# Linear attention ahead of two MoE layers: numerators computed by query, normalised there, and transposed back

### What does this kernel compute?

```python
def phi(x):                                   # x: 8 x 8 x 576 x 64, w_phi: 64 x 128
    proj = np.einsum('bhsd,df->bhsf', x, w_phi)
    proj = proj - np.max(np.abs(proj), axis=-1, keepdims=True)
    return np.concatenate([np.exp(proj), np.exp(-proj)], axis=-1)
q_p, k_p = phi(q), phi(k)
kv = np.einsum('bhsf,bhsd->bhfd', k_p, v)
z = np.sum(k_p, axis=2)
num = np.einsum('bhsf,bhfd->bhsd', q_p, kv)
den = np.einsum('bhsf,bhf->bhs', q_p, z)[..., None] + 1e-06
attn = num / den                              # 64 heads, 576 queries, 64 columns
x = attn.transpose(0, 2, 1, 3).reshape(4608, 512)
h = x @ moe_w_in                              # 512 x 2048
x2 = (h * np.cos(h)) @ moe_w_out              # 2048 x 512
# then a layer of 8 experts, each row to its best one: relu(x2 @ w1[e]) @ w2[e], 512 x 1024 x 512
```

### What was edited?

The 65 columns of a head's key-value sums (64 of numerators, one of the denominator) are kept without repeating the last. The numerators are computed with the exponentials of the queries as the stationary operand, 64 queries at a time, in the two column halves of the array: 40 matmuls with 65 columns at the end of a step, into two banks. In the next step VectorE adds 1e-6 to the 10 denominators of a partition, takes 10 reciprocals, and multiplies in one instruction, after the first chunk's maxima and before the second's. TensorE transposes the 5 tiles of x back, after its transposes of the second chunk of q, and ScalarE copies them out for the store. On TensorE the key-value sums now follow these transposes.

```diff
-            kvs = [room[:, 2 * SEQ:2 * SEQ + 4 * P].rearrange("p (g w) -> p g w", w=P),
-                   sb("kvs1", [P, 4, P])]
+            VW = DH + 1
+            GROUPS = (SEQ + P - 1) // P
+            kvs = [room[:, 2 * SEQ:2 * SEQ + 4 * VW].rearrange("p (g w) -> p g w", w=VW),
+                   sb("kvs1", [P, 4, VW])]
-            rden = [sb(f"rden{i}", [P, SEQ // 2]) for i in range(2)]
+            rden = sb("rden", [P, 2, GROUPS])
+            x_tok = sb("x_tok", [P, GROUPS, P])
...
-            ps_num, ps_den = pb("ps_num"), pb("ps_den")
+            ps_num = a.enter_context(nc.psum_tensor("ps_num", [P, 2, 512], F32))
+            num_rows = ps_num[:, :, 0:GROUPS * VW].rearrange("p h (g w) -> p h g w", w=VW)
+            x_turned = ps_num[:, :, :].rearrange("p h w -> p (h w)")
...
                         for s in range(2):
-                            at = (2 * h + s) * P
+                            at = (2 * h + s) * VW
                             for x in range(SPLIT):
-                                for half in (slice(0, P // 2), slice(P // 2, P)):
-                                    ins = nc.tensor.matmul(ps_kv[half, at:at + DH + 1],
+                                for half in (slice(0, DH), slice(DH, P)):
...
+
+                        if not mid:
                             return
-                        j, jpar = (m, mpar) if c == 0 else (m - 1, par)
-                        if c == 0:
-
-                            pe.wait_ge(qexp_done, NC * (j + 1))
-                            pe.wait_ge(kv_copied, j + 1)
-                        for bank, cols, free in ((ps_den, slice(DH, P), den_done), (ps_num, slice(0, DH), xo_done)):
-
-                            wait(pe, free, 2 * j + c)
-                            for s in range(2):
-                                for h in range(2):
-                                    at = h * SEQ + c * HS
-                                    ins = nc.tensor.matmul(bank[h * DH:(h + 1) * DH, 0:HS], kvs[jpar][:, 2 * h + s, cols],
-                                                           eq[jpar][:, s, at:at + HS], start=(s == 0), stop=(s == 1))
-                            ins.then_inc(num_done, 1)
+
+                        pe.wait_ge(qexp_done, NC * (m + 1))
+                        pe.wait_ge(kv_copied, m + 1)
+                        wait(pe, xo_done, m)
+                        for h in range(2):
+                            for g in range(GROUPS):
+                                for s in range(2):
+                                    for u in range(2):
+                                        at = h * SEQ + min(g * P + u * DH, SEQ - DH)
+                                        ins = nc.tensor.matmul(num_rows[u * DH:(u + 1) * DH, h, g, :],
+                                                               eq[mpar][:, s, at:at + DH], kvs[mpar][:, 2 * h + s, :],
+                                                               start=(s == 0), stop=(s == 1))
+                        ins.then_inc(num_done, 1)
+
+                    def transpose_x():
+
+                        if not last:
+                            return
+                        pe.wait_ge(x_tok_done, m)
+                        for g in range(GROUPS):
+                            ins = nc.tensor.transpose(x_turned[:, g * P:(g + 1) * P], x_tok[:, g, :], ident[:, :])
+                        ins.then_inc(xT_done, 1)
 
                     if part != "end":
-                        key_values(0)
+                        transpose_q(0)
                         project(0)
                         project(1)
-                        transpose_q(0)
-                        numerators(1)
                         transpose_q(1)
+                        transpose_x()
+                        key_values(0)
+                        transpose_q(2)
                         key_values(1)
-                        transpose_q(2)
                         project(2)
                     if part != "begin":
-                        numerators(0)
+                        numerators()
 
                 pipeline(pe, step)
                 return step
...
-                    def denominators(c):
-
-                        if not (mid, last)[c]:
+                    def copy_x():
+
+                        if not last:
                             return
-                        j = m if c == 0 else m - 1
-                        act.wait_ge(num_done, 4 * j + 2 * c + 1)
-
-                        wait(act, xo_done, 2 * (j - 1) + c + 1)
-                        nc.scalar.activation(rden[c][:, :], ps_den[:, 0:HS], ACT.Copy, bias=1e-6).then_inc(den_done, 1)
+                        on, par_was = before(pair, 2)
+                        act.wait_ge(xT_done, m)
+
+                        wait(act, xo_stored[par_was], 16 * on)
+                        nc.scalar.activation(xo[par_was][:, :], x_turned[:, 0:SEQ], ACT.Copy).then_inc(xo_done, 1)
...
                         exp_k(pair_before, 2)
                         exp_q(0)
-                        denominators(1)
                         between()
                         exp_q(1)
                         exp_k(now, 0)
+                        copy_x()
                         exp_q(2)
                         exp_k(now, 1)
-                    if part != "begin":
-                        denominators(0)
...
-                        wait(dve, num_done, 4 * (m - 1))
-                        sums = ps_kv[:, :].rearrange("p (g w) -> p g w", w=P)
-                        nc.vector.tensor_copy(kvs[mpar][:, :, 0:DH], sums[:, :, 0:DH])
-                        nc.vector.tensor_copy(kvs[mpar][:, :, DH:P],
-                                              sums[:, :, DH:DH + 1].to_broadcast([P, 4, DH])).then_inc(kv_copied, 1)
-
-                    def normalise(c, between=lambda: None):
-                        if not (mid, last)[c]:
-                            between()
+                        wait(dve, num_done, m - 1)
+                        nc.vector.tensor_copy(kvs[mpar].rearrange("p g w -> p (g w)"),
+                                              ps_kv[:, 0:4 * VW]).then_inc(kv_copied, 1)
+
+                    def normalise():
+                        if not last:
                             return
-                        j, (jn, jpar) = (m, mp) if c == 0 else (m - 1, (n - 1, par))
-                        dve.wait_ge(den_done, 2 * j + c + 1)
-                        nc.vector.reciprocal(rden[c][:, :], rden[c][:, :]).then_inc(rden_done, 1)
-                        dve.wait_ge(rden_done, 2 * j + c + 1)
-                        if c == 0:
-
-                            wait(dve, xo_stored[jpar], 16 * jn)
-                        between()
-                        dve.wait_ge(num_done, 4 * j + 2 * c + 2)
-                        nc.vector.tensor_tensor(xo[jpar][:, c * HS:(c + 1) * HS], ps_num[:, 0:HS],
-                                                rden[c][:, :], ALU.mult).then_inc(xo_done, 1)
+
+                        dve.wait_ge(num_done, m)
+                        nc.vector.tensor_scalar(rden[:, :, :], num_rows[:, :, :, DH], 1e-6, None, ALU.add).then_inc(den_done, 1)
+                        dve.wait_ge(den_done, m)
+                        nc.vector.reciprocal(rden[:, :, :], rden[:, :, :]).then_inc(rden_done, 1)
+                        dve.wait_ge(rden_done, m)
+                        wait(dve, xT_done, m - 1)
+                        nc.vector.tensor_tensor(x_tok[:, :, :].rearrange("p g (h d) -> p h g d", d=DH),
+                                                num_rows[:, :, :, 0:DH],
+                                                rden[:, :, :].unsqueeze(3).to_broadcast([P, 2, GROUPS, DH]),
+                                                ALU.mult).then_inc(x_tok_done, 1)
 
                     if part != "end":
                         subtract_max(0)
+                        normalise()
                         subtract_max(1)
-                        normalise(1, between=copy_kv)
+                        copy_kv()
                         subtract_max(2)
-                    if part != "begin":
-                        normalise(0)
...
                             if first and f == 0:
-                                step(LAST, False, True, True, part="end")
-                            if first and f == 1:
                                 step(BEYOND, False, False, True)
```

More of the change, by code:

```diff
@@ L211, in attention_then_two_moe_layers @@
             rden_done = sem("rden_done")
+            x_tok_done = sem("x_tok_done")
+            xT_done = sem("xT_done")
             xo_done = sem("xo_done")
@@ L215, in attention_then_two_moe_layers @@
             NC = TILES // CT
-            HS = SEQ // 2
             SPLIT = SLOTS // 2
@@ L311, in step @@
                         on, par_was = before(pair, 2)
-                        pool.wait_ge(xo_done, 2 * (i - 1))
+                        pool.wait_ge(xo_done, i - 1)
```

(53 more changed lines are left out.)

### What did one profiled run look like?

The page is one execution under the profiler, slowest core; times in us unless marked ns, Lnnn a source line. Parts: engine busy times, 40 slices in busy tenths (PEclk is TensorE's granted clock), DMA queues, the critical chain, the costliest instruction groups (busy, mean ns, idle before and its releaser), DMA issues. The chain is left out here.

```text
span 1717.3 us, 33677 instructions
## 1 busy us (share of the span) xinstructions
PE 1656.7 (96%) x11139; PEld 1341.5 (78%) x11140; DVE 1116.0 (65%) x1966; ACT 726.1 (42%) x1680; POOL 456.3 (27%) x580
## 2 busy tenths in 40 slices
PE   7999999999999999999999999999899999999996
PEld 5666666667888888888888888888788888888885
DVE  5888888878777777777787777777523333333332
ACT  5776677664454444444444444433211111111111
POOL 2222222234232323333232323210221212121211
PEclk9999999999999999999999999999899999999999
DMA  4444444435453535353444435342351133116600
GB/s 168 169 149 148 166 168 158 144 125 190 174 190 134 187 135 193 134 187 138 156 172 158 168 136 190 123 135 74 113 196 37 45 140 138 37 44 232 238 30 18
DMA packets 82860, 241.97 MB, mean 141 GB/s; under 512 B 16065, under 2 KB 16450, under 8 KB 77392
## 3 DMA queue, kind: packets, MB, share of 16 engines
q1 hardware_dynamic: 72400, 212.29, 35.0%
q0 software_dynamic: 10368, 28.53, 4.9%
HBM read 144.28 MB, written 98.65 MB: 141 GB/s over the span
## 5 line engine op out<-in xcount | busy, mean ns | idle before, releaser
L933 PE MATMUL ps_y<-weights,g_hi 128*128 128x512 f32 x1152 | 355.4, 390 | 3.6 <-DVE g_lo L1219 3.6
L816 POOL TENSOR_TENSOR e_split<-e_split 128x512 fp32r<-128x512 f32 x128 | 165.0, 1289 | 447.9 <-ACT e_split L1049 447.9
L933 PEld LDWEIGHTS ps_y<-weights,g_hi 128*128 128x128 f32 x1152 | 215.7, 188 | 50.6 <-DVE g_lo L1219 6.1
L1043 ACT ACTIVATE angle<-angle,half_pi 128x512 f32<-128x512 f32 x144 | 104.4, 725 | 300.2 <-DVE angle L1239 300.2
L933 PE MATMUL ps_y<-weights,g_lo 128*128 128x512 f32 x576 | 224.3, 389 | 0.0
L917 PE MATMUL ps_h<-x_hi,weights 128*128 128x512 f32 x640 | 213.1, 394 | 0.2 <-issue 0.2
L1532 PE MATMUL ps_out<-weights,t_hi 128*128 (+1 forms) x624 | 196.6, 396 | 2.0 <-DVE t_lo L1717 2.0
L917 PE MATMUL ps_h<-x_odd,weights 128*128 128x512 f32 x768 | 187.5, 393 | 0.0
L1516 PE MATMUL ps_hid<-weights,r_hi 128*128 (+1 forms) x624 | 172.0, 398 | 1.9 <-DVE r_lo L1688 1.5
L1227 DVE TENSOR_SCALAR turns<-turns 128x512 f32<-128x512 f32 x144 | 73.5, 510 | 141.3 <-ACT turns L1027 137.7
L917 PEld LDWEIGHTS ps_h<-x_odd,weights 128*128 128x128 f32 x768 | 142.3, 188 | 29.2 <-issue 0.2
(11 more groups left out here) (221 smaller groups left out, 3105.9 us busy)
## 6 DMA issues: line engine op xcount, KB each, us to landing
expert_weights_split<-e_split SPq DMA_DIRECT2D x128, 512.0 KB, 2.7
weights<-expert_weights_split SPq DMA_DIRECT2D x40, 1024.0 KB, 6.4
e_split<-in_moe_w SPq DMA_DIRECT2D x128, 256.0 KB, 2.7
vv<-in_v_pad SPq DMA_DIRECT2D x32, 640.0 KB, 3.9
place<-in_qk_t SPq DMA_DIRECT2D x16, 576.0 KB, 4.6
qk<-in_qk_t SPq DMA_DIRECT2D x16, 576.0 KB, 4.4
x_transposed<-room POOLq DMA_DIRECT2D x32, 288.0 KB, 4.3
x_rows<-place SPq DMA_DIRECT2D x9, 1024.0 KB, 5.1
```

Of the source, the lines that this page charges most:

```text
L816: nc.gpsimd.tensor_tensor(e_split[f % 2][:, 1, :], e_split[f % 2][:, 1, :].bitcast(F32), e_split[f % 2][:, 0, :].bitcast(F32), ALU.subtrac ...
L933: ins = nc.tensor.matmul(ps_y[j][:, :], x, wout_s[:, f, s, :], start=(f == 0 and n == 0), stop=(f == FT - 1 and n == 2))
L1043: nc.scalar.activation(angle[f % 2][:, :], angle[f % 2][:, :], ACT.Sin, bias=half_pi[:, 0:1], scale=-1.0).then_inc(cos_done, 1)
```

### How long did it take before?

| what | before |
|---|---|
| time, median of 3 runs (range) | 1719.63 us (1718.74 to 1719.84) |
| the profiled execution | 1718.96 us, span 1717.3 us |
| TensorE busy | 1656.7 us, 96% |
| VectorE busy | 1116.0 us, 65% |
| ScalarE busy | 726.1 us, 42% |
| 200 to 300 us: TensorE, VectorE, ScalarE busy | 92.76, 87.67, 71.28 us |
| 200 to 300 us: granted TensorE clock | 1.00 |
| 200 to 330 us: reciprocals (two in a step) | 23, mean 1948 ns |
| VectorE's maxima of k, of q, and the subtraction (128x384) | 552, 547, 557 ns |
| attention stage, first to last reciprocal beside the cosine layer | ends at about 389 us |

### What was predicted before the run?

TensorE was taken to set the attention step: 11.3 us less 1.5 us freed plus a 2.1 us stall gives 11.9 us, 18 us more over 31 steps, less about 1 us of drain: 1736 us, 8 in 10 between 1718 and 1749.

### Did it help?

New time over old: 1.0204, so slower.

The changed kernel takes 1753.35 us (median of 3 runs, 1753.32 to 1757.54), against 1719.63 us before: 33.7 us slower, ratio 1.0204 with a 95% interval of 1.0184 to 1.0224. The profiled execution took 1757.54 us, the longest of the three, at a mean clock of 0.972 (the other two 0.974); the rows and counts of the changed kernel are of this one.

The account below looks back on a forecast made before the run.

Parts of the forecast that it names:

- the forecast's mechanism: Attention stage: TensorE stalls 2.1 us at the transposes of x; a step grows 0.6 us, 18 us over 31 steps.
- That TensorE, not VectorE, sets the stage: Attention stage: TensorE, busy 92.8 of 100 us, sets the 11.3 us step; VectorE's relief alone buys little.
- That TensorE would stand at the transposes of x: Middle of TensorE's step: normalising takes 4.6 us from the numerators' end, against 2.5 us of other work; stall 2.1 us.
- That the new work on TensorE is a little less: TensorE's step: 4.1 us go, 2.6 us of matmuls and 0.8 us of transposes come; 9.8 us a step without stall.
- That the drain beside the cosine layer gives back about 1 us: End of the attention stage: the drain beside the next stage gives back about 1 us.
- That the stall costs only itself: Attention step: a stall of 2.1 us makes a step of 11.9 us, 0.6 us longer.
- The way to a faster kernel: Attention step: quicker small operations and product, better-overlapping numerators; stall about 1 us, step 10.9 us, about 1707 us; faster 0.19.

### Why was the prediction wrong?

The main cause of the 33.7 us: TensorE idles for 1.75 to 1.86 us in each step, waiting until VectorE has normalised behind the first chunk's maxima, and shortly behind that wait its clock drops to half in 20 of 29 steps, which makes the next 1.8 us of TensorE's work take 3.1 us (156.57 to 159.64 in the trace, where 169.54 to 171.34 is the same work at full clock). With the wait filled by useless transposes, and the hand-over no earlier, the kernel took 1725.44 us: 27.9 us of the loss is the clock. With VectorE normalising first there was neither wait nor fall, and the kernel took 1663.41 us, 56.8 us faster than the kernel before, measured beside it at 1720.21 us.

That the kernel came out slower, as forecast, rests only in part on the forecast's mechanism: without the fall of the clock the kernel with the filled wait was 5.4 us slower than the kernel before (1720.03 us beside it), where 16.4 us were forecast.

- **That TensorE, not VectorE, sets the stage: right.** VectorE's work fell from 87.67 to 49.78 us in 100 us, and the stage became longer. With normalising first TensorE was busy in 100.00 of 100 us.
- **That TensorE would stand at the transposes of x: right.** The stall was put at 2.1 us, the sum of 0.5 (transposes of q), 0.97, 1.5, 0.6, 0.84 and 0.2 us, less 2.5 us of other work. The trace shows waits of 1.75 and 1.86 us; by the steps it is 2.0 us, 11.5 us of a step without a fall less the 9.50 us of one without a wait. The new product took 0.82 us for the estimated 0.84, the two small operations 0.44 us from the first one's start to the product's (154.55 to 154.99) for the estimated 0.6.
- **That the new work on TensorE is a little less: right, but mis-sized.** The sum had 9.8 us for a step without a stall; with VectorE normalising first it was 9.50 us. The numerators took 2.5 us (2.6 expected), the five transposes 0.6 us (0.8 expected); the 1.02 us for each of the four bank groups that went was read from the trace. Over 31 steps 0.3 us is 9 us, and the 0.1 us by which the stall was shorter another 3 us: with these sizes the mechanism that was priced gives about 1724 us rather than 1736 us, and the kernel with the filled wait, which has the same hand-over and no fall of the clock, took 1725.44 us.
- **That the drain beside the cosine layer gives back about 1 us: not seen.** From that layer's first matmul to the end the traces show 1343.4 us, against 1341.7 us before.
- **That the stall costs only itself: this step failed.** "A stall of 2.1 us makes a step of 11.9 us" has no term for a slower clock. The sum took the durations of rows at a clock of 1.00 and set them behind a new idle stretch; in the rows of the kernel before, TensorE's longest wait was 0.8 us. Behind that stretch, in a step with a fall, the granted clock showed 0.53 and 0.50, the first half of the key-value sums 2.31 instead of 1.39 us and the transposes of q behind them 0.90 instead of 0.55 us. The steps came to 12.56 us on average where 11.9 us was forecast, and the time of 1753.35 us lies beyond the range's upper end of 1749 us.
- **The way to a faster kernel** that was named, a stall of about 1 us, did not come about; where the stall was made shorter still (0.5 us left) by moving 1.3 us of key-value sums ahead of the transposes, the kernel took 1680.88 us.

The Trainium skill, "TensorE: Matmul & The Clock Gate", section "HAM oscillation — how this bites in real kernels", says that a kernel whose bursts of matmuls are parted by waits can have its clock throttled in the waits and start each burst at the low rate. The trace agrees that waits inside a loop are followed by half the clock, here some 3 us of it behind a wait of 1.86 us, which is shorter than the waits of that section's example. It differs in when: TensorE resumed at 1.00 and the clock fell 0.9 us later, and 9 of 29 waits brought no fall. The Trainium skill, the same page, has two levels in the table of clock states in its Part 1, 1.2 and 2.4 GHz; in the stretches read here 0.50 and 1.00 of full speed are these two, and the values between them are means over a stretch in which it changed.

What decides in which steps the clock falls stays open: waits of 1.75 us and of 1.86 us come with a fall and without one, so the length of the wait alone does not tell, and no run here was made to tell the cases apart.

### What carries over to other kernels?

When work on the engine that sets the time is made to wait in the middle of a dense loop, price not only the wait but also a slower clock behind it, and look at the granted clock of each stretch, not at its mean over the kernel. A value that was ready to be finished when a step began should be finished before work that depends on this step's own first results: here the place of one line, VectorE's normalising ahead of the first maxima, was worth 90 us. If the order must stay, put independent matmuls into the wait; even useless ones gave back 27.9 us here.

### What was not expected of the hardware?

A wait of 1.75 to 1.86 us in a step of which TensorE is otherwise busy was followed by half the clock in 20 of 29 steps, and the fall came only 0.1 to 1.5 us after TensorE had resumed. Waits of 0.3 to 0.7 us, also one in each step, never brought it in 29 steps, neither with key-value sums moved ahead of the transposes nor with the wait filled. The 11 useless transposes took only 1.2 us of the wait, and the clock stayed at 1.00.

The 40 numerator matmuls in the two column halves of the array (float32, 64 stationary and 65 moving columns) took 2.5 us (162.05 to 164.53), where the 16 with 288 moving columns that they replace took 4.1 us. For each moving column that is 0.95 and 0.89 ns (quotients of these times by 2600 and 4608 columns): the gain is in fewer columns, not in quicker ones.
